# Attention's last two turnings in the score banks, the first expert product before the last of them, and two operand halves moved from GpSimd to VectorE

## The diff under test

Groups 30 and 31, the last two, are turned in the banks of the scores (0 and 1) instead of banks 6 and 7. TensorE's wait before the first product is then for the reduction of group 29, and the last group is turned after the first product. The wait for all reductions moves behind the first product of the second pair. GpSimd makes five of the first batch's seven low halves in one run, with the last small steps of attention between or behind them, and VectorE makes the other two before it reduces the last group.

```diff
+    LAST_TURNS = 2
+    def turn_bank(g):
+        return prep_ps[:, prep_bank["turn", g]] if g < GROUPS - LAST_TURNS else score_ps[:, g - GROUPS + LAST_TURNS]
...
+    X_LO_POOL = 5
+    def wait_x_lo(engine, b, n=PRODUCTS - 1):
+        if b == 0:
+            engine.wait_ge(s_x_lo, min(n + 1, X_LO_POOL))
+        if b > 0 or n >= X_LO_POOL:
+            engine.wait_ge(s_x_lo_dve, PRODUCTS * b + n + 1 - X_LO_POOL)
...
         def turn_group(g):
-            bank = prep_space(("turn", g))
+            if g < GROUPS - LAST_TURNS:
+                prep_space(("turn", g))
+            else:
+                pe.wait_ge(s_masked, UNITS)
+            bank = turn_bank(g)
...
-            if part == 0 and 0 <= g - 1 < GROUPS:
+            if part == 0 and 0 <= g - 1 < GROUPS - 1:
                 turn_group(g - 1)
...
-        pe.wait_ge(s_norm, 2 * GROUPS - 1)
+        pe.wait_ge(s_norm, 2 * (GROUPS - LAST_TURNS) - 1)
         for pr in range(PAIRS):
             for at in range(2 * PRODUCTS):
                 product(pr, at)
+                if pr == 0 and at == 0:
+                    turn_group(GROUPS - 1)
+                if pr == 1 and at == 0:
+                    pe.wait_ge(s_norm, 2 * GROUPS - 1)
...
# VectorE's loop
-            if part == 1 and 0 <= g - 1 < GROUPS:
+            if part == 1 and 0 <= g - 1 < GROUPS - 1:
                 normalise(g - 1)
...
+            if u == UNITS + 3:
+                split_x_lo(0, 5)
+                split_x_lo(0, 6)
+                normalise(GROUPS - 1)
             if UNITS + 1 <= u < UNITS + 4:
                 for i, piece in PUMP["attention", u - 1]:
                     split_item_lo(i, piece)
...
# GpSimd's loop
-            if part == 0 and 0 <= g - 1 < GROUPS:
+            if part == 0 and 0 <= g - 1 < GROUPS - LAST_TURNS:
                 add_epsilon(g - 1)
-            if part == 1 and 0 <= g - 1 < GROUPS:
+            if part == 1 and 0 <= g - 1 < GROUPS - LAST_TURNS - 1:
                 scale_head(g - 1)
...
-            if UNITS - 1 <= u < UNITS + 4:
-                split_first_x_lo(u - UNITS + 1)
+            if u == UNITS - 1:
+                for n in range(3):
+                    split_first_x_lo(n)
+                for g in range(GROUPS - LAST_TURNS, GROUPS):
+                    add_epsilon(g)
+                for n in range(3, 5):
+                    split_first_x_lo(n)
+                for g in range(GROUPS - LAST_TURNS - 1, GROUPS):
+                    scale_head(g)
...
-        for n in (5, 6):
-            split_first_x_lo(n)
```

More of the change, by code:

```diff
@@ L179, in lsh_attention_then_two_moe_layers @@
     s_x_sum_dve = signal("s_x_sum_dve")
-    s_x_hi, s_x_lo, s_w_sum = signal("s_x_hi"), signal("s_x_lo"), signal("s_w_sum")
+    s_x_hi, s_x_lo, s_x_lo_dve = signal("s_x_hi"), signal("s_x_lo"), signal("s_x_lo_dve")
+    s_w_sum = signal("s_w_sum")
     s_load = [signal(f"s_load{i}") for i in range(RAW)]
@@ L520, in load_item @@
             elif i == FIRST + STAGES:
-                sp.wait_ge(s_x_lo, PRODUCTS * B)
+                wait_x_lo(sp, B - 1)
             elif i == FIRST + STAGES + 1:
@@ L731, in product @@
                 pe.wait_ge(s_x_hi, PRODUCTS * b + n + 1)
-                pe.wait_ge(s_x_lo, PRODUCTS * b + n + 1)
+                wait_x_lo(pe, b, n)
             of_sums, tile, step = B_OPS[n]
@@ L980, in copy_tokens @@
             if b > 0 and step == 0:
-                act.wait_ge(s_x_lo, PRODUCTS * b)
+                wait_x_lo(act, b - 1)
             act.activation(xr[:, kk, half * HALF:(half + 1) * HALF], bank[:, 0:HALF], ACT.Copy,
@@ L1240, in normalise @@
             u = slice(g * GROUP, (g + 1) * GROUP)
-            bank = prep_ps[:, prep_bank["turn", g]]
+            bank = turn_bank(g)
             dst = tokens[:, b * NB + half * GROUP:b * NB + (half + 1) * GROUP, hb * D:(hb + 1) * D]
@@ L1250, in split_x_lo @@
             dve.wait_ge(s_x_hi, PRODUCTS * b + n + 1)
-            dve.tensor_tensor(x_ops[:, n, 1], A_OPS[n], x_ops[:, n, 0].bitcast(f32), ALU.subtract).then_inc(s_x_lo)
+            dve.tensor_tensor(x_ops[:, n, 1], A_OPS[n], x_ops[:, n, 0].bitcast(f32),
+                              ALU.subtract).then_inc(s_x_lo_dve)
         def sum_tokens(n):
@@ L1258, in sum_tokens @@
                 dve.wait_ge(s_xt_copy, 16)
-                dve.wait_ge(s_x_lo, PRODUCTS)
+                wait_x_lo(dve, 0)
                 dve.tensor_tensor(xs[:, 0], a21, a22, ALU.add).then_inc(s_x_sum_dve)
```

## The program it belongs to

```python
# masked attention: 2 batches x 8 heads, 768 rows, head size 64; equal 6-bit buckets only
scores = where(q_bucket == k_bucket, (q @ k.T) / 8, -1e9)
attn = exp(scores - max) / (sum + 1e-9);  x = attn @ v        # -> 1536 x 512
# first layer, gated, 512 -> 1536 -> 512
xn = x / rms(x) * rms_g
x = (silu(xn @ w_gate) * (xn @ w_val)) @ w_out
# second layer: each token with x @ w_skip > 0 goes to one of 8 experts
y = x + gate * (relu(x @ w1[e]) @ w2[e])                       # 512 -> 1024 -> 512
```

## Baseline

| | |
|---|---|
| median of 3 runs | 709.94 us (708.16 to 711.44) |
| profiled execution: time, span | 708.2 us, 706.4 us |
| TensorE busy | 681.2 us, 96% of the span |
| VectorE busy | 573.9 us, 81% |
| ScalarE busy | 456.7 us, 65% |
| GpSimd busy | 280.9 us, 40% |
| mean granted clock of TensorE | 0.993 |
| operand products, L737 (1008 matmuls) | 189.7 us, idle before them 5.9 us, of it 3.7 us for L1244 |

### Its profile

How to read it: one execution, slowest core, us unless ns; L and a number is a source line. 1 busy time by engine, 2 the same in 40 slices (tenths; PEclk the granted TensorE clock), 3 DMA queues, 4 the chain that set the end, 5 groups by cost and what they waited for, 6 DMA issues and landing times.

```text
span 706.4 us, 12499 instructions
## 1 busy us (share of the span) xinstructions
PE 681.2 (96%) x4089; PEld 621.5 (88%) x4089; DVE 573.9 (81%) x1068; ACT 456.7 (65%) x926; POOL 280.9 (40%) x486
## 2 busy tenths in 40 slices
PE   5999999999999998799999999999999999999997
PEld 4899999999999987789999997999999988788886
DVE  2999999999899998787777799757577676699994
ACT  3888888889888879654454455524434444477871
POOL 4745555545755584893423242222132001213211
PEclk9999999999999999899999999999999999999999
DMA  5021321314020000222221221621122437799991
GB/s 157 24 91 32 105 61 53 90 54 150 24 90 24 24 24 1 64 86 90 66 79 36 90 60 62 236 91 47 44 90 90 128 116 275 267 307 389 380 337 37
DMA packets 43877, 78.99 MB, mean 112 GB/s; under 512 B 3994, under 2 KB 22434, under 8 KB 43809
## 3 DMA queue, kind: packets, MB, share of 16 engines
q1 hardware_dynamic: 41680, 74.26, 31.8%
q0 software_dynamic: 1280, 3.65, 1.5%
q10 hardware_dynamic: 848, 0.22, 0.1%
HBM read 63.99 MB, written 8.39 MB: 102 GB/s over the span
## 4 chain that ended last, share of the span: by engine, by line
PE 56%; DVE 4%; ACT 2%; issue 2%; POOL 0%; POOLq 0%; DVEq 0%; ACTq 0%
PE psum L737 23%; PE psum L758 14%; PE psum L877 6%; PE psum L917 6%; DVE w_split L1274 1%; PE psum L778 1%; PE psum L894 1%; PE psum L769 1%; PE psum L818 1%; ACT x_ops L989 1%; ACT exps L968 1%; DVE x_ops L1251 0%; PE psum L647 0%; PE psum L661 0%; PE psum L854 0%
## 5 line engine op out<-in xcount | busy, mean ns | idle before, releaser
L737 PE MATMUL psum<-x_ops,w_split 128*128 128x384 f32 x1008 | 189.7, 341 | 5.9 <-DVE tokens L1244 3.7
L737 PEld LDWEIGHTS psum<-x_ops,w_split 128*128 128x128 f32 x1008 | 179.0, 190 | 13.0 <-DVE tokens L1244 3.9
L1274 DVE TENSOR_TENSOR w_split<-weight_raw,w_split 128x512 fp32r<-128x512 f32 (+1 forms) x158 | 142.3, 935 | 0.9 <-ACT w_split L1002 0.9
L1002 ACT CAST w_split<-weight_raw 128x512 fp32r<-128x512 f32 (+1 forms) x158 | 107.6, 725 | 17.2 <-PE psum L758 17.2
L961 ACT CAST et_hi<-psum 128x384 fp32r<-128x384 f32 x192 | 87.6, 492 | 30.1 <-PE psum L647 29.7
L1225 DVE CUSTOM_DVE_ANT_0 masked<-psum,penalty 128x768 f32<-128x768 f32 x96 | 91.2, 950 | 14.3 <-DVE penalty L1216 7.8
L1234 DVE TENSOR_TENSOR et_lo<-psum,et_hi 128x384 fp32r<-128x384 f32 x192 | 97.0, 545 | 5.2 <-ACT et_hi L961 4.8
L968 ACT ACTIVATE exps<-masked,row_bias 128x768 f32<-128x768 f32 x96 | 91.7, 956 | 6.5 <-DVE row_bias L1225 6.4
L647 PE MATMUL psum<-ident,exps 128*128 128x128 f32 x576 | 92.1, 274 | 2.4 <-DVE et_lo L1234 2.0
L758 PE MATMUL psum<-w_split,act_hi 128*128 128x512 f32 x288 | 90.8, 396 | 0.0
L1600 POOL TENSOR_TENSOR weight_raw<-weight_raw 128x256 f32<-128x256 f32 x24 | 19.5, 812 | 154.3 <-DVE w_split L1274 95.3
(11 more groups left out here) (182 smaller groups left out, 1264.3 us busy)
## 6 DMA issues: line engine op xcount, KB each, us to landing
weight_raw<-in_moe_w_dram SPq DMA_DIRECT2D x46, 512.0 KB, 5.7
q_lh<-q_hl SPq DMA_DIRECT2D x32, 192.0 KB, 2.9
weight_raw<-in_moe_w_gate_dram SPq DMA_DIRECT2D x12, 512.0 KB, 3.6
weight_raw<-in_moe_w_val_dram SPq DMA_DIRECT2D x12, 512.0 KB, 3.6
weight_raw<-in_moe_w_out_dram SPq DMA_DIRECT2D x12, 512.0 KB, 3.6
xs<-in_moe_w_dram SPq DMA_DIRECT2D x9, 512.0 KB, 6.2
raw_more<-in_moe_w_dram SPq DMA_DIRECT2D x9, 512.0 KB, 5.5
v_raw<-in_v_dram SPq DMA_DIRECT2D x8, 384.0 KB, 4.9
```

The costliest lines, as they stand in the source:

```text
L737: m = pe.matmul(psum[:, bank_of(at), 0:HALF], weight(i + of_sums, part)[:, w], x_ops[:, n, x_part, kk], start=(n in (0, 1, 4) and kk == 0 ...
L1002: act.copy(weight(i, 0)[:, cols], raw_of(i)[:, cols]).then_inc(s_hi)
L1274: dve.tensor_tensor(weight(i, 1)[:, cols], raw_of(i)[:, cols], weight(i, 0)[:, cols].bitcast(f32), ALU.subtract).then_inc(s_lo)
```

## Forecast, written ahead of the run

The prediction took TensorE to bound the kernel almost everywhere, except where it idles between attention and the first expert products. Gains of 3.1 + 0.8 = 3.9 us off 709.94 gave 706.0 us, range 703.2 to 709.0.

## On the chip

Change in run time: -0.42%.

| | before | after |
|---|---|---|
| median of 20 runs each | 709.80 us | 707.85 us (705.37 to 709.51) |
| ratio to the kernel before | | 0.9958, 95% interval 0.9948 to 0.9969 |
| profiled execution: time, span | 708.2, 706.4 us | 706.39, 704.6 us |
| VectorE busy | 573.9 us | 572.5 us |
| GpSimd busy | 280.9 us | 276.0 us |

What follows compares the result with a forecast made beforehand.

Steps and rivals of the forecast that it cites:

- the sum of 3.9 us: Predicted gain off 709.94 us: 3.1 us from product 3 moving up plus 0.8 us from less GpSimd work beside VectorE.
- three outcomes with chances: Whole kernel: faster by over 0.5% (0.54), within 0.5% (0.41), slower by over 0.5% (0.05).
- the first product start at about 283.1 us: Between attention and the first expert products: TensorE starts some 4.8 us earlier than 287.89, not all of it kept.
- product 2 at about 287.5: Product 2 waits until ScalarE, after two casts, table load and one weight piece, empties product 0's bank; about 2 us idle.
- the first addition at about 289.1: VectorE's addition, which product 3 needs, comes at about 289.1 instead of 292.14, moving product 3 up about 3.1 us.
- the four pieces: VectorE's four weight pieces after attention should end near 283.5 instead of 285.3, as GpSimd's halves end near 281.3.
- The two halves: VectorE takes on two halves before its last reduction, estimated at 1.0 us each.
- VectorE paces the pair as before: From the first addition on, VectorE paces the rest of the first pair, with 3.6 us less GpSimd work beside it.
- 0.8 us more: Rest of the first pair: further gain put on less GpSimd work beside VectorE, 0.8 us.
- the early start: First product ahead of attention's last turning: about 4.8 us earlier, with 3.1 us left at product 3.
- The way to the other side: GpSimd's run slows VectorE on the last scores' chain, halves delay bank freeing; first pair ends later, about 711.5 us.
- keeps the gain to the end: After the first pair, TensorE is busy from then on and keeps the 3.9 us to the kernel's end.

## Review

### Why the prediction was right, and where its terms were off

The forecast was 706.0 us, with 703.2 to 709.0 as its range; measured were 707.85 us and 3.0 us off (ratio 0.9958, 0.9948 to 0.9969). Direction and range held, the sum of 3.9 us being 0.9 us too large. Of the three outcomes with chances, the likeliest (0.54, faster by over 0.5%) did not come; it was the second, within 0.5% (0.41). The split of the sum was wrong.

The words used below: a product is six matmuls of the first layer into one of two banks, counted from 0; a half is the low part of an operand (128x768), a piece that of a weight (128x512); the first addition is VectorE's first reading of a product's bank, for which product 3 waits. The stretch that the change acts on reaches from attention's end (the start of its last matmul) to the first down projection. Times within a kernel are read from one profiled execution of it.

The main cause of the measured outcome: GpSimd's late work ends earlier, which took 2.0 us off with TensorE's first product still held back behind VectorE's last reduction, as before (0.9972, 0.9953 to 0.9990). In the kernel before, GpSimd made its last halves until 294.1 us. That slowed VectorE's pieces beside them, held a small step that VectorE needed, and put off the sums of the next weights until then; in the changed one these sums start at 288.25 us. With GpSimd's work as before, the early first product took nothing off (1.0012, 0.9997 to 1.0027). Both together took 3.0 us off, and shortened the stretch from attention's end to the first down projection from 25.53 to 22.97 us, where the traces of the two parts alone show 24.62 and 26.45. The first addition moves only with both: it came at 292.14 us before, at 292.46 with the early product alone, at 292.39 with GpSimd's and VectorE's part alone, and at 289.96 in the changed kernel. That two halves went to VectorE is not needed for the gain: with them back on GpSimd behind its small steps, the kernel took 3.1 us off (0.9957, 0.9938 to 0.9975).

- The prediction let the first product start at about 283.1 us, and product 2 at about 287.5 after about 2 us of idle time. They started at 283.23 and at 287.79, after 1.86 us. Right; the two casts, the table load and one piece on ScalarE were the right chain.
- It put the first addition at about 289.1 and so moved product 3 up by 3.1 us. The addition came at 289.96, or at 289.60 with attention's end 0.36 us later taken off: it moved up by 292.14 - 289.60 = 2.5 us. The term was mis-sized by 0.6 us. VectorE was through with the four pieces at about 283.8 us (the same 0.36 taken off) and not at 283.5, and a small copy that took 0.14 us before took 0.69 beside GpSimd's sums. The two halves had their price: 2.03 us from the start of the first to the start of what followed, where 2.0 had been put.
- It said that from there VectorE paces the pair as before, and that less of GpSimd's work beside it gives 0.8 us more: this step failed. From the first addition's end to the first down projection it took 15.49 us before and 15.48 us after, so nothing was added. The freed VectorE did give time: with only GpSimd's and VectorE's part of the change the same stretch took 307.27 - 292.95 = 14.32 us, 1.17 us less. But in the changed kernel the low clock took it back. The prediction quoted the clock of 0.50 and then left it out of the sum. TensorE now had two waits, of 1.86 us ahead of product 2 and of 1.34 us ahead of product 3. The clock fell again, at about 288.8 us, while product 2 ran between them, and stood low until about 295.7 us in place of 293.8, for 5.2 us behind the first addition where it had been 1.1. With TensorE kept busy in both waits by matmuls that nothing reads, the clock stayed at 1.00, the stretch took 13.79 us in place of 15.48, and the kernel took 5.4 us off (0.9924, 0.9897 to 0.9950).
- It booked 3.1 of its 3.9 us as what is kept of the early start. That was wrong as well. The early start is worth something only if VectorE and GpSimd can follow: with it alone VectorE waited 2.27 us for one step of 0.23 us on GpSimd, and TensorE stood 4.34 us ahead of product 3.
- The way to the other side, GpSimd's unbroken run slowing the last scores' chain, did not come about: VectorE's mask, its step on the scores, took 0.95 and 0.96 us beside it, as before. The other half of it, VectorE's two halves standing ahead of the addition, cost about 0.7 us of that addition's time, counted from attention's end (288.89 us with both back on GpSimd), but that kernel ran as long as the changed one.
- It said that TensorE, busy from then on, keeps the gain to the end. In the traces 2.18 of the 2.56 us are left at the first down projection of the second pair, behind one more wait for VectorE of 0.27 us, and they stay.

No error made up for another: one term was 0.6 us too large and the other came to nothing. As measured in the traces they make 2.5 us, within the interval of the 3.0 us (2.2 to 3.7).

What is not settled: how much of the last 1.0 us, between 2.0 with one part and 3.0 with both, is the early start. Their intervals overlap in time (0.7 to 3.3 us off with the one part); only the traces, one of each kernel, 24.62 against 22.97 us, show a difference.

### What to carry to other kernels

When one engine is freed from a wait, list what each of the others still has to do in the next ten microseconds before counting the gain: here the wait came back as one on ScalarE's table load and one on VectorE's first addition. An engine off the critical path with small steps behind large ones (0.23 us behind a half of 2.26 us) can hold two others; order its small steps first. And a wait broken into two shorter ones can leave TensorE's clock low for as long as before (about 6.8 us here in both kernels); what that costs depends on whether anything else is late at that time, and must be part of the sum.

### What the runs showed of the hardware

- **The clock fell after shorter gaps than the one before.** In the kernel before, TensorE stood idle 3.71 us, and the granted clock fell to 0.50 at about 287.0 us, within that gap. In the changed one it stood idle 1.86 and 1.34 us with six matmuls between, and the clock fell all the same, at about 288.8 us, while those six ran. The length of one gap does not settle it: with VectorE's two halves behind its first addition, TensorE had a gap of 1.89 us at the same place and the clock stayed at 1.00; it fell only at about 294.2 us, 1.9 us after a second gap, of 1.51 us, had ended. Filled with matmuls that left 0.31 and 0.52 us, it stayed at 1.00. The Trainium skill's page "TensorE: Matmul & The Clock Gate", section "Why this matters for your kernels", warns against idle gaps between bursts of matmuls only from a length above that of the gaps of 1.86, 1.34, 1.89 and 1.51 us. Here these shorter ones were followed by the low clock, and the measurement decides.
- **A low clock can cost nothing.** Keeping it up gave about 2.4 us in the changed kernel and nothing in the one before (1.0015, 0.9999 to 1.0031): there the faster TensorE then waited 0.91 and 2.41 us for VectorE and ScalarE, the latter held by GpSimd.
- **VectorE beside GpSimd.** A piece of 128x512 with both sources in SBUF took 0.68 us with GpSimd idle (at 296.80 in the changed kernel), and 2.08 us at 292.61 in the kernel before, where GpSimd's last half ran until 294.14; the mask, which reads PSUM and SBUF, took 0.95 us beside halves. The Trainium skill's page "SBUF — State Buffer", section "SBUF: two separate sides", says that of a VectorE instruction with two SBUF inputs and a GpSimd one that reads SBUF, the one that starts first shuts the other out for the whole instruction. The durations agree: from the piece's start to the half's end are 1.53 us, and with the 0.68 us of the piece that makes 2.21, where 2.08 were measured.
- **A second stretch of low clock, of varying length.** Near 590 us every profile shows one. TensorE was busy before it, in part with the many narrow matmuls of the routing scores (128x9); whether these bring it about was not tested. Windows of the kernel before:

```profile
585.00:590.00 5.00, 5.00 (x49) 5.00 (x47) 1.38 (x2) 2.07 (x3) 0.00 (x0) 1.00 1.01 351
590.00:595.00 5.00, 4.71 (x27) 3.16 (x26) 4.38 (x16) 2.18 (x4) 0.60 (x1) 0.66 1.05 404
```

By the granted clock from 575 to 610 us (0.95 in the kernels before and after, 0.85 in five of the other six) it is from 3.5 to 10.5 us long. The mean clock differs between runs of one kernel too, and the time with it: the changed kernel's runs reach from 705.37 us at 0.993 to 709.51 us at 0.982. That this is the same stretch is likely but not shown, as one trace of each kernel was kept. That is why the spans of single profiles don't rank the kernels here, and the first pair's length was used beside the ratios.
